# Gathered rows turned by a DMA transpose of 16-bit planes in place of TensorE's transposes

## The chip, the cores and the metric

The kernel runs on one core of a Trainium2 chip. The metric is the device time of one execution in microseconds (us). The engines of the core run their own instruction streams and meet through semaphores: TensorE (PE in the profile; PEld are its weight loads), VectorE (DVE), ScalarE (ACT), GpSimd (POOL) and SyncE (SP), which here only issues DMAs.

## What is computed

Three layers in a row, in float32. First, chunked attention: 4 x 8 heads, 768 positions of width 64, in chunks of 32 queries with 56 local keys and 8 memory keys. Its output, as 3072 rows of 512, is x of a mixture of experts; the result of that goes through a last dense layer.

```python
def _moe_ref(x, w_gate, w_noise, noise, w1, w2):      # x (3072, 512), 8 experts, F = 1024
    noisy_logits = x @ w_gate + np.log1p(np.exp(x @ w_noise)) * noise
    top2 = np.argpartition(-noisy_logits, 2, axis=1)[:, :2]
    ...                                               # softmax over the two: top2_w
    for e in range(8):
        for k in range(2):
            mask = top2[:, k] == e
            h = np.maximum(x[mask] @ w1[e], 0.0)
            out[mask] += top2_w[mask, k, None] * (h @ w2[e])

def _moe2_ref(x, w1, w2, w3, w_out):                  # 512 -> 768 -> 512
    h = np.maximum(np.maximum(x @ w1, x @ w2), x @ w3)
    return h @ w_out
```

## The kernel before

Each engine has one hand-written stream; what stands first in it runs first, and every dependency is a semaphore wait in front of an instruction. There are four stages.

**Attention** goes through 24 tiles of 128 rows (u), double-buffered. SP's loop issues, for each tile, the loads of q and k two tiles ahead (`load_kq`, once the scores that read the buffer are done), the load of v (`load_v`) and the store of the finished rows to `x_rows` in HBM (`store_x`, once `normed` says that they are there), in this order. GpSimd spreads q into a block layout (`spread`, L360). TensorE computes scores (S_ps, L954), turns the probabilities (T_ps) and the finished rows of the tile before (XT_ps, L987), does the gate product (G_ps) and the product with v (O_ps). VectorE finds the maxima and divides by the sums (`norm`, L703, which writes xa), ScalarE takes the exponentials and copies (`low`, `xta_copy`, L486).

**Routing** sorts the 6144 pairs of row and expert into up to 55 tiles of 128 rows, one expert a tile; 53 of them hold rows with this input. Meanwhile the first expert's weights are loaded in 8 pieces of 128x1024 (`raw`) and split by GpSimd into a high part wH and a remainder wL.

**Expert tiles**, t = 0 to 54. GpSimd gathers the tile's 128 rows from `x_rows` by an indirect DMA (`gather`), two to three tiles ahead. TensorE turns them in four transposes (`xg_t`, XG_ps, L1058); ScalarE copies the high part (xTH, L547), VectorE makes the remainder (xTL, L849). TensorE's order in a tile is `h_t(t)`, `xg_t(t + 2)`, `up(t + 1)`, `down(t)`: every product is three matmuls, high by high, high by low, low by high. Between them ScalarE and VectorE turn H_ps into hs and HT_ps into hTH and hTL (L853). For each of the next eight weight stages, ScalarE copies pieces of two chunks to wH (`high_due`, L568), GpSimd subtracts (`low_part`, L390), and SP loads the next chunk into the freed `raw` buffer (`load_w`, L316, which waits for w_split); 32 such pieces fall into the tiles.

**The last layer** gathers the experts' results, adds them and runs the dense layer in groups of four tiles.

Transposes that nobody reads (`keep_warm`) keep TensorE's clock up while it waits: 50 of them, then `xg_t(0)`, then 10, then `xg_t(1)` and `up(0)` at the start of the expert tiles.

Of the kernel before, what the change touches and what calls it, by code (L numbers as in the profile page):

```python
# [9 lines left out]
I32 = mybir.dt.int32  # L10
ACT = mybir.ActivationFunctionType
ALU = mybir.AluOpType
# [42 lines left out]
def build(nc, qT, kW, vW, wgn, noise, weights, out):  # L55
    x_dram = nc.dram_tensor("x_rows", (N, D), F32, kind="Internal").ap()
    y_dram = nc.dram_tensor("y_rows", (ROWS, D), F32, kind="Internal").ap()

    with ExitStack() as ctx:
# [9 lines left out]


# [69 lines left out]
        xg = [sb(f"xg{i}", [P, D], F32, sc) for i in range(2)]  # L140
# [8 lines left out]
        g_more = [sb(f"g_more{i}", [P, D], F32, sc) for i in range(4)]  # L149
        sc.close()  # L150
# [38 lines left out]
        XG_ps = ps("XG_ps", [P, DK, P], sc)  # L189
# [48 lines left out]
        w_landed = [sem(f"w_landed{i}") for i in range(2)]  # L238
        w_high = sem("w_high")
# [5 lines left out]
        xg_T = sem("xg_T")  # L245
# [33 lines left out]
        def _(sp):  # L279
# [32 lines left out]

            def load_w(n, r, j, first=False):
                if not first:
                    sp.wait_ge(w_split, n - 1)
                sp.dma_start(raw[j][:], weights[bass.ds(n, 1)].rearrange("o p c -> (o p) c")).then_inc(w_landed[j], 16)  # L316

            load_w(0, 0, 0, True)
            load_w(1, 0, 1, True)
# [20 lines left out]
        def _(pool):  # L340
# [43 lines left out]


            def low_part(n, j, at):
# [50 lines left out]
            for j in range(2):  # L437
                pool.wait_ge(xg_landed[j], 16 * ((T + 1 - j) // 2))
            pool.wait_ge(xg_T, T)
# [31 lines left out]
        def _(act):  # L471
# [15 lines left out]

            act.wait_ge(const_dve, 2)
# [4 lines left out]
            xta_copy(0, 0, True)  # L493
            exps(2, 0)
            low(2, 0)
            xta_copy(1, 1, True)
            exps(3, 1)
            with act.Fori(0, U // 2 - 2) as i:
                for j in range(2):
                    u = 2 * i + 3 + j  # L500
                    low(u, (1 + j) % 2)
                    xta_copy(u - 1, j)
                    exps(u + 1, j)
            low(U - 1, 1)
            xta_copy(U - 2, 0)
            xta_copy(U - 1, 1)

# [81 lines left out]
            act.dma_start(y_dram[SURE * P:ROWS, :], x_dram[0:ROWS - SURE * P, :]).then_inc(y_filled, 16)  # L589
# [80 lines left out]
        def _(dve):  # L670
# [22 lines left out]
            def norm(u, r, j, first=False):  # L693
# [6 lines left out]
                if not first:  # L700
                    dve.wait_ge(x_stored[j], 16 * r)
# [144 lines left out]

            def xT_low(t, j):
                dve.wait_ge(xTH_ready, t + 1)
                dve.tensor_tensor(xTL[j][:], XG_ps[:], xTH[j][:].bitcast(F32), ALU.subtract).then_inc(xTL_ready, 1)  # L849
# [4 lines left out]

            xT_low(0, 0)
            xT_low(1, 1)
            with dve.Fori(0, (T - 3) // 2) as i:
# [49 lines left out]
            def split_rest(n0, n1):  # L907

                for n in range(n0, n1):
                    at = slice(n * CH % RING, n * CH % RING + CH)  # L910
                    dve.wait_ge(w_landed[n % 2], 16 * (n // 2 + 1))
# [26 lines left out]
        def _(pe):  # L938
# [114 lines left out]
            def xg_t(t, r, j, first=False):  # L1053
                pe.wait_ge(xg_landed[j], 16 * (r + 1))
                if not first:
# [59 lines left out]
            xg_t(1, 0, 1)  # L1115
            up(0, 0, True)
            h_t(0, True)
            xg_t(2, 1, 0)
# [3 lines left out]
            xg_t(3, 1, 1)  # L1122
# [10 lines left out]
            with pe.Fori(0, (T - 3 - (SURE - 2)) // 2) as i:  # L1133
                for j in range(2):
                    t = 2 * i + SURE - 2 + j
                    h_t(t)
                    xg_t(t + 2, i + SURE // 2, j)
                    up_if_any(t + 1, (1 + j) % 2)
                    down_if_any(t, j)
            for t in range(T - 3, T):  # L1140
                h_t(t)
                if t + 2 < T:
                    xg_t(t + 2, (t + 2) // 2, t % 2)
# [139 lines left out]
```

## Time and profile before

| | |
|---|---|
| time, median of 3 runs | 1266.9 us (1266.87 to 1268.27) |
| span of the profiled execution | 1265.9 us |
| TensorE busy | 1213.4 us, 96% |
| VectorE, ScalarE, GpSimd busy | 341.8, 350.0, 344.5 us |
| chain that ended last: TensorE's share | 91% |
| moved by DMA | 123.35 MB, 97 GB/s over the span |

The profile is of one execution; its time is its span, 1265.9 us, and what lies around it. A busy share is an average over stages with different limits, so rows are read stage by stage. "Idle before, releaser" names what ended an engine's wait.

### The profile page before, as it was taken

How to read it: one execution, taken by the hardware profiler on the slowest of the kernel's cores; microseconds unless marked ns; L12 is line 12 of the kernel's file. 1: busy time of each engine (PE TensorE's matmuls, PEld its weight loads, DVE VectorE, ACT ScalarE, POOL GpSimd, SP SyncE). 2: the span in 40 equal slices, each digit the busy share in tenths (PEclk: the TensorE clock that was granted, in tenths of full speed). 3: DMA queues.
4: the chain of work that ended last, by engine and by line, in shares of the span. 5: the costliest groups of instructions: out<-in, count | busy, mean ns of one | idle time of the engine just before them, and what ended most of it. 6: DMA issues, size and time to landing. Idle time of an engine off the chain costs nothing.

```text
span 1265.9 us, 22835 instructions
## 1 busy us (share of the span) xinstructions
PE 1213.4 (96%) x7266; PEld 1016.6 (80%) x7267; DVE 341.8 (27%) x514; ACT 350.0 (28%) x482; POOL 344.5 (27%) x344
## 2 busy tenths in 40 slices
PE   7997399999999999999999999989999999999998
PEld 7886378888888888888888888878888888888887
DVE  5776821111111111111111111134441413232120
ACT  2333013334243342332433323321121111111111
POOL 4445415224152242340342513322120201110000
PEclk9998689999999999999999999989999999999999
DMA  8997215223233132241332413332111111110001
GB/s 273 312 322 238 97 34 182 101 70 106 82 116 108 50 124 83 68 147 41 108 108 75 138 53 107 101 99 70 50 50 50 43 57 34 51 36 24 25 1 67
DMA packets 44468, 123.35 MB, mean 97 GB/s; under 512 B 5808, under 2 KB 5936, under 8 KB 44400
## 3 DMA queue, kind: packets, MB, share of 16 engines
q1 hardware_dynamic: 28512, 80.10, 19.1%
q0 software_dynamic: 8240, 27.01, 7.8%
q10 hardware_dynamic: 7680, 15.73, 3.3%
q8 instruction: 27, 0.44, 0.1%
q14 instruction: 9, 0.07, 0.0%
HBM read 96.34 MB, written 28.31 MB: 98 GB/s over the span
## 4 chain that ended last, share of the span: by engine, by line
PE 91%; DVE 3%; DMA 2%; issue 1%; ACT 1%; POOL 1%; SPq 0%; ACTq 0%; POOLq 0%; DVEq 0%
PE A_ps L1049 8%; PE A_ps L1051 8%; PE A_ps L1050 8%; PE H_ps L1049 8%; PE Y_ps L1049 8%; PE Y_ps L1051 8%; PE H_ps L1051 8%; PE H_ps L1050 8%; PE Y_ps L1050 8%; PE HT_ps L1080 4%; DMA kS<-kW 2%; PE XG_ps L1058 2%; PE C_ps L1051 1%; PE C_ps L1050 1%; PE X_ps L1051 1%; PE X_ps L1050 1%
## 5 line engine op out<-in xcount | busy, mean ns | idle before, releaser
L390 POOL TENSOR_TENSOR wL<-raw,wH 128x1024 f32 (+1 forms) x72 | 171.6, 2401 | 249.8 <-ACT wH L568 247.9
L853 DVE TENSOR_TENSOR hTL<-HT_ps,hTH 128x1024 fp32r<-128x1024 f32 x55 | 67.4, 1225 | 566.6 <-ACT hTH L552 566.6
L1049 PE MATMUL A_ps<-x2TH,wH 128*128 128x512 f32 (+1 forms) x456 | 176.4, 387 | 1.4 <-DVE x2TL L879 1.4
L1051 PE MATMUL A_ps<-x2TH,wL 128*128 128x512 f32 (+1 forms) x456 | 174.3, 382 | 0.0
L1050 PE MATMUL A_ps<-x2TL,wH 128*128 128x512 f32 (+1 forms) x456 | 174.3, 382 | 0.0
L1049 PE MATMUL H_ps<-wH,xTH 128*128 x424 | 171.5, 404 | 1.4 <-issue 1.4
L1049 PE MATMUL Y_ps<-wH,hTH 128*128 x424 | 167.1, 394 | 2.6 <-DVE hTL L853 2.6
L1051 PE MATMUL Y_ps<-wH,hTL 128*128 x424 | 166.3, 392 | 0.0
L1051 PE MATMUL H_ps<-wH,xTL 128*128 x424 | 166.2, 392 | 0.0
L1050 PE MATMUL H_ps<-wL,xTH 128*128 x424 | 164.8, 389 | 0.0
L1050 PE MATMUL Y_ps<-wL,hTH 128*128 x424 | 164.6, 388 | 0.0
L1049 PEld LDWEIGHTS A_ps<-x2TH,wH 128*128 128x128 f32 x456 | 85.6, 188 | 19.5 <-DVE x2TL L879 1.6
L1051 PEld LDWEIGHTS A_ps<-x2TH,wL 128*128 128x128 f32 x456 | 85.6, 188 | 18.7
L1050 PEld LDWEIGHTS A_ps<-x2TL,wH 128*128 128x128 f32 x456 | 85.6, 188 | 17.8
L530 ACT COPY ys<-Y_ps 128x512 f32<-128x512 f32 x53 | 31.1, 587 | 240.0 <-PE Y_ps L1051 240.0
L1049 PEld LDWEIGHTS Y_ps<-wH,hTH 128*128 128x128 f32 x424 | 79.7, 188 | 18.7 <-issue 2.8
L1051 PEld LDWEIGHTS Y_ps<-wH,hTL 128*128 128x128 f32 x424 | 79.6, 188 | 18.6
L1051 PEld LDWEIGHTS H_ps<-wH,xTL 128*128 128x128 f32 x424 | 79.6, 188 | 18.5
L1050 PEld LDWEIGHTS Y_ps<-wL,hTH 128*128 128x128 f32 x424 | 79.6, 188 | 17.7
L1049 PEld LDWEIGHTS H_ps<-wH,xTH 128*128 128x128 f32 x424 | 79.8, 188 | 16.1 <-issue 1.9
L1050 PEld LDWEIGHTS H_ps<-wL,xTH 128*128 128x128 f32 x424 | 79.8, 188 | 15.6
L524 ACT ACTIVATE hs<-H_ps 128x1024 f32<-128x1024 f32 x54 | 55.5, 1028 | 100.3 <-PE H_ps L1051 99.3
(185 smaller groups left out, 1466.9 us busy)
## 6 DMA issues: line engine op xcount, KB each, us to landing
raw<-weights SPq DMA_DIRECT2D x76, 512.0 KB, 3.5
y_rows<-ys ACTq DMA_DIRECT2D x53, 256.0 KB, 2.9
vS<-vW SPq DMA_DIRECT2D x24, 520.0 KB, 5.0
kS<-kW SPq DMA_DIRECT2D x24, 344.0 KB, 4.7
qs<-qT SPq DMA_DIRECT2D x24, 256.0 KB, 3.7
x_rows<-xa SPq DMA_DIRECT2D x24, 256.0 KB, 4.4
out<-raw SPq DMA_DIRECT2D x24, 256.0 KB, 2.0
y_rows<-x_rows ACTq DMA_DIRECT2D x1, 1792.0 KB, 8.8
```

Source lines behind the costliest of these rows:

```text
L390: pool.tensor_tensor(wL[:, bass.ds(at, CH)], raw[j][:], wH[:, bass.ds(at, CH)].bitcast(F32), ALU.subtract).then_inc(w_split, 1)
L524: act.activation(hs[:], H_ps[:], ACT.Relu).then_inc(h_ready, 1)
L530: act.copy(ys[j][:], Y_ps[j][:]).then_inc(y_ready, 1)
L853: dve.tensor_tensor(hTL[:], HT_ps[:], hTH[:].bitcast(F32), ALU.subtract).then_inc(hTL_ready, 1)
L1049: mm(out_, xH, wH_, start=first, stop=False)
L1050: mm(out_, xH, wL_, start=False, stop=False)
L1051: return mm(out_, xL, wH_, start=False, stop=last)
L1058: last = tr(XG_ps[:, k, :], xg[j][:, k * P:(k + 1) * P], ident[:])
L1080: last = tr(HT_ps[:, k, :], hs[:, k * P:(k + 1) * P], ident[:])
```

## The change

The gathered rows are no longer turned by TensorE. A DMA transpose, issued by SP, moves 128x128 blocks of 16-bit elements; a float32 row is therefore kept as two planes, its 512 low halves and then its 512 high halves. ScalarE makes the planes in the attention stage (`planes`) and SP stores those. GpSimd gathers rows of planes, waiting for the transpose that read the buffer; SP transposes all eight blocks in one DMA (`transpose_x`); VectorE puts the halves together again (`x_join`, into xc), and xTH and xTL are made from xc. SP no longer loads the weights (apart from the last two chunks): GpSimd issues each load right behind the subtraction that frees its buffer. The fill of unused rows of `y_rows` reads weights instead of x. In front of the first expert tile TensorE does 50 and 60 warming transposes with no transposes of x between or behind them.

```diff
-    x_dram = nc.dram_tensor("x_rows", (N, D), F32, kind="Internal").ap()
+    x_dram = nc.dram_tensor("x_rows", (N, 2 * D), U16, kind="Internal").ap()
...
+        xp = [sb(f"xp{i}", [P, 2, D], U16, sc) for i in range(2)]
...
-        xg = [sb(f"xg{i}", [P, D], F32, sc) for i in range(2)]
+        xg = [sb(f"xg{i}", [P, 2 * D], U16, sc) for i in range(2)]
...
+        xTp = [sb(f"xTp{i}", [P, 2 * DK, P], U16, sc) for i in range(2)]
+        xc = sb("xc", [P, DK, P], F32, sc)
...
             def store_x(u, j):
-                sp.wait_ge(normed, u + 1)
-                sp.dma_start(x_dram[bass.ds(u * P, P), :], xa[j][:]).then_inc(x_stored[j], 16)
+                sp.wait_ge(x_planes, u + 1)
+                sp.dma_start(x_dram[bass.ds(u * P, P), :], xp[j][:].rearrange("p two c -> p (two c)")).then_inc(x_stored[j], 16)
...
-            with sp.Fori(0, NCH // 2 - 1) as i:
-                for j in range(2):
-                    load_w(2 * i + 2 + j, i + 1, j)
+
+            def transpose_x(t, r, j, first=False):
+                sp.wait_ge(xg_landed[j], 16 * (r + 1))
+                sp.sem_inc(sp_waited, 1)
+                if not first:
+                    sp.wait_ge(x_joined, t - 1)
+                sp.sem_inc(sp_waited, 1)
+                sp.dma_start_transpose(out=xTp[j][:], in_=xg[j][:]).then_inc(xT_landed[j], 16)
...
+            for n in range(POOL_CH + 2, NCH):
+                sp.wait_ge(w_split, n - 1)
+                sp.dma_start(raw[n % 2][:], weights[n]).then_inc(w_last[n % 2], 16)
...
                 pool.tensor_tensor(wL[:, bass.ds(at, CH)], raw[j][:], wH[:, bass.ds(at, CH)].bitcast(F32),
                                    ALU.subtract).then_inc(w_split, 1)
+                pool.wait_ge(w_split, n + 1)
+                apart()
+                pool.dma_start(raw[j][:], weights[bass.ds(n + 2, 1)].rearrange("o p c -> (o p) c")
+                               ).then_inc(w_landed[j], 16)
...
             def gather(t, r, j, first=False):
                 if not first:
-                    pool.wait_ge(xg_landed[j], 16 * r)
-                    pool.wait_ge(xg_T, t - 1)
+                    pool.wait_ge(xT_landed[j], 16 * r)
...
+            def planes(u, r, j, first=False):
+                act.wait_ge(normed, u + 1)
+                if not first:
+                    act.wait_ge(x_stored[j], 16 * r)
+                act.copy(xp[j][:],
+                         xa[j][:].bitcast(U16).rearrange("p (c two) -> p two c", two=2)).then_inc(x_planes, 1)
...
             def xTH_copy(t, j, first=False):
-                act.wait_ge(xg_T, t + 1)
+                act.wait_ge(x_joined, t + 1)
                 if not first:
                     act.wait_ge(l1_done, t - 1)
-                act.copy(xTH[j][:], XG_ps[:]).then_inc(xTH_ready, 1)
+                act.copy(xTH[j][:], xc[:]).then_inc(xTH_ready, 1)
...
-            act.dma_start(y_dram[SURE * P:ROWS, :], x_dram[0:ROWS - SURE * P, :]).then_inc(y_filled, 16)
+            filler = weights.rearrange("n p c -> (n p c)")[0:(ROWS - SURE * P) * D].rearrange("(r d) -> r d", d=D)
+            act.dma_start(y_dram[SURE * P:ROWS, :], filler).then_inc(y_filled, 16)
...
                 if not first:
-                    dve.wait_ge(x_stored[j], 16 * r)
+                    dve.wait_ge(x_planes, u - 1)
...
+            def x_join(t, r, j):
+                dve.wait_ge(xT_landed[j], 16 * (r + 1))
+                dve.wait_ge(xTL_ready, t)
+                dve.tensor_copy(xc[:].bitcast(U16).rearrange("p k (c two) -> p two k c", two=2),
+                                xTp[j][:].rearrange("p (two k) c -> p two k c", two=2)).then_inc(x_joined, 1)
...
                     hT_low(t)
                     xT_low(t + 2, j)
+                    x_join(t + 3, i + 1 + j, 1 - j)
...
-            def xg_t(t, r, j, first=False):
-                pe.wait_ge(xg_landed[j], 16 * (r + 1))
-                if not first:
-                    pe.wait_ge(xTL_ready, t)
-                for k in range(DK):
-                    last = tr(XG_ps[:, k, :], xg[j][:, k * P:(k + 1) * P], ident[:])
-                last.then_inc(xg_T, 1)
...
-            xg_t(0, 0, 0, True)
-            keep_warm(HT_ps[:, 1, :], 10)
+            keep_warm(HT_ps[:, 1, :], 60)
...
                     h_t(t)
-                    xg_t(t + 2, i + 2, j)
                     up(t + 1, (1 + j) % 2)
                     down(t, j)
```

How the instructions stand now. In ScalarE's loop over the attention tiles, before, one tile reads as follows (pD is the copy of the probabilities, xTa that of the turned rows, pr the exponentials):

```order
L480 COPY pD<-T_ps 64x16x32 [waits pv,probs_T]
L486 COPY xTa<-XT_ps 128x512 [waits gated,xta_ps]
L473 REGISTER_ALU
L474 ACTIVATE pr<-pr 128x512 [waits shifted]
L498 REGISTER_ALU
```

and with the change:

```order
L503 COPY pD<-T_ps 64x16x32 [waits pv,probs_T]
L509 COPY xTa<-XT_ps 128x512 [waits gated,xta_ps]
L515 COPY xp<-xa 128x1024 [waits x_stored1,normed]
L496 REGISTER_ALU
L497 ACTIVATE pr<-pr 128x512 [waits shifted]
```

The copy into planes, xp, stands behind xTa of the same rows and ahead of the exponentials of a later tile. In SP's loop over the attention tiles, before, from one store to the next:

```order
L293 ISA [waits normed]
L293 DMA x_rows<-xa 128x512
L283 ISA [waits scores]
L283 DMA qs<-qT 128x512
L284 ISA
L284 DMA kS<-kW 128x688
L289 ISA [waits pv]
L289 DMA vS<-vW 128x1040
```

and with the change:

```order
L304 ISA [waits x_planes]
L304 DMA x_rows<-xp 128x1024
L294 ISA [waits scores]
L294 DMA qs<-qT 128x512
L295 ISA
L295 DMA kS<-kW 128x688
L300 ISA [waits pv]
L300 DMA vS<-vW 128x1040
```

No instruction moved here; the store in front of the loads waits for ScalarE's copy instead of `norm`. In VectorE's loop over the expert tiles, with the change, one tile reads:

```order
L895 TENSOR_TENSOR hTL<-HT_ps,hTH 128x1024 [waits hTH_ready]
L890 REGISTER_ALU
L891 TENSOR_TENSOR xTL<-xc,xTH 128x512 [waits xTH_ready]
L884 ISA
L886 COPY xc<-xTp 128x2x512 [waits xTL_ready,xT_landed1]
```

The last row is new: the join, which waits for the transpose of the tile after the one whose xTL stands before it, and behind which the next tile's hTL stands.

## Rows read from the trace of the kernel before

**Rows 1.** Busy time by stage: from:to, length, engines, PEclk, DMA share, GB/s.

```profile
30.00:108.00 78.00, 73.56 (x1421) 69.67 (x1422) 55.84 (x108) 30.48 (x54) 31.18 (x54) 1.00 0.93 316
150.00:176.00 26.00, 22.17 (x117) 16.42 (x117) 13.43 (x35) 1.39 (x3) 3.89 (x7) 0.67 0.08 23
176.00:837.00 661.00, 654.52 (x3191) 545.92 (x3191) 98.09 (x108) 231.40 (x279) 211.63 (x167) 1.00 0.30 96
```

**Rows 2.** Chain that ended last, in two expert tiles: start us, us, what.

```profile
208.63 0.87 PE HT_ps L1080 x8
...
220.94 0.87 PE HT_ps L1080 x8
221.82 0.44 PE XG_ps L1058 x4
```

**Rows 3.** Timeline of SP's issues: start us, us, engine line op out<-in.

```profile
1.32 0.42 SPq L284 DMA_DIRECT2D kS<-kW  x1
...
17.18 0.36 SPq L284 DMA_DIRECT2D kS<-kW  x1
...
83.86 0.33 SPq L284 DMA_DIRECT2D kS<-kW  x1
...
87.16 0.36 SPq L293 DMA_DIRECT2D x_rows<-xa  x1
...
91.38 0.35 SPq L293 DMA_DIRECT2D x_rows<-xa  x1
...
92.80 0.33 SPq L284 DMA_DIRECT2D kS<-kW  x1
...
101.13 0.43 SPq L284 DMA_DIRECT2D kS<-kW  x1
```

**Rows 4.** Timeline of the other engines around these issues, attention stage.

```profile
4.68 0.61 POOL L360 TENSOR_SCALAR qD<-qs 64x512 f32<-64x512 f32 x1 [1.31 <-DMA kS<-kW]
...
21.47 0.61 POOL L360 TENSOR_SCALAR qD<-qs 64x512 f32<-64x512 f32 x1 [2.72 <-DMA kS<-kW]
...
85.88 1.20 PE L954 MATMUL S_ps<-kS,qD 128*64 128x64 f32 x32 [0.23 <-POOL qD L360]
86.30 0.69 DVE L703 TENSOR_TENSOR xa<-O_ps,rden 128x512 f32<-128x512 f32 x1 [0.21 <-DVE rden L698]
88.26 0.58 ACT L486 COPY xTa<-XT_ps 128x512 f32<-128x512 f32 x1
88.64 0.61 POOL L360 TENSOR_SCALAR qD<-qs 64x512 f32<-64x512 f32 x1 [2.14 <-DMA kS<-kW]
90.19 1.20 PE L954 MATMUL S_ps<-kS,qD 128*64 128x64 f32 x32 [0.15 <-POOL qD L360]
```

**Rows 5.** Groups by line: line engine op shapes xcount, busy us, mean ns, idle before.

```profile
L853 DVE TENSOR_TENSOR hTL<-HT_ps,hTH 128x1024 fp32r<-128x1024 f32 x55 | 67.4, 1225 | 566.6 <-ACT hTH L552 566.6
...
L568 ACT CAST wH<-raw 128x1024 f32 x64 | 64.0, 1047 | 39.5 <-issue 39.5
```

**Rows 6.** Timeline of the step from routing to the first expert tile.

```profile
165.72 6.80 PE L944 MATMUL HT_ps<-ident 128*128 128x128 f32 x50
...
167.72 1.20 POOL L412 DMA_INDIRECT xg<-x_rows,ix  x1 [0.98 <-POOL ix L409]
...
176.33 0.49 PE L1049 MATMUL H_ps<-wH,xTH 128*128 x1 [1.12 <-issue]
```

**Rows 7.** DMA issues: out<-in, engine, count, KB each, median us to landing.

```profile
raw<-weights SPq DMA_DIRECT2D x76, 512.0 KB, 3.5
...
y_rows<-x_rows ACTq DMA_DIRECT2D x1, 1792.0 KB, 8.8
xg<-x_rows,ix POOLq DMA_INDIRECT x55, 4.4
```

**Rows 8.** Timeline of GpSimd in an expert tile that carries a weight piece.

```profile
214.51 4.78 POOL L390 TENSOR_TENSOR wL<-raw,wH 128x1024 f32 x2 [6.51 <-ACT wH L568]
...
220.23 0.99 POOL L412 DMA_INDIRECT xg<-x_rows,ix  x1 [0.81 <-POOL ix L409]
```

More of the change, by code:

```diff
@@ L10 @@
 I32 = mybir.dt.int32
+U16 = mybir.dt.uint16
 ACT = mybir.ActivationFunctionType
@@ L67, in ps @@
             return scope.enter_context(nc.psum_tensor(name, shape, F32))
+        sc = ExitStack()
+        sb("under_slots", [P, RING + W], F32, sc)
+        xp = [sb(f"xp{i}", [P, 2, D], U16, sc) for i in range(2)]
+        sc.close()
         wH = sb("wH", [P, RING], F32R)
@@ L188, in build @@
         Y_ps = [ps(f"Y_ps{i}", [P, D], sc) for i in range(2)]
-        XG_ps = ps("XG_ps", [P, DK, P], sc)
         sc.close()
@@ L238, in build @@
         w_landed = [sem(f"w_landed{i}") for i in range(2)]
+        w_last = [sem(f"w_last{i}") for i in range(2)]
         w_high = sem("w_high")
@@ L244, in build @@
         xg_landed = [sem(f"xg_landed{i}") for i in range(2)]
-        xg_T = sem("xg_T")
+        x_planes = sem("x_planes")
+        xT_landed = [sem(f"xT_landed{i}") for i in range(2)]
+        x_joined = sem("x_joined")
+        sp_waited = sem("sp_waited")
         xTH_ready = sem("xTH_ready")
@@ L311, in _ @@
             load_v(U - 1, 1)
-            def load_w(n, r, j, first=False):
-                if not first:
[L315 to L319, printed above, removed]
             for u in range(U - 3, U):
                 store_x(u, u % 2)
-            with sp.Fori(0, NCH // 2 - 1) as i:
-                for j in range(2):
-                    load_w(2 * i + 2 + j, i + 1, j)
+            def transpose_x(t, r, j, first=False):
[5 more added lines that the diff above has]
+                sp.dma_start_transpose(out=xTp[j][:], in_=xg[j][:]).then_inc(xT_landed[j], 16)
+            transpose_x(0, 0, 0, True)
+            transpose_x(1, 0, 1, True)
+            with sp.Fori(0, (T - 3) // 2) as i:
+                for j in range(2):
+                    transpose_x(2 * i + 2 + j, i + 1, j)
+            transpose_x(T - 1, (T - 1) // 2, 0)
+            for n in range(POOL_CH + 2, NCH):
+                sp.wait_ge(w_split, n - 1)
+                sp.dma_start(raw[n % 2][:], weights[n]).then_inc(w_last[n % 2], 16)
             def store_o(u, j):
@@ L383, in _ @@
                                      ).then_inc(wide_iotas, 1)
+            for j in range(2):
+                pool.dma_start(raw[j][:], weights[j]).then_inc(w_landed[j], 16)
             def low_part(n, j, at):
@@ L437, in _ @@
             for j in range(2):
-                pool.wait_ge(xg_landed[j], 16 * ((T + 1 - j) // 2))
-            pool.wait_ge(xg_T, T)
+                pool.wait_ge(xT_landed[j], 16 * ((T + 1 - j) // 2))
             pool.wait_ge(y_filled, 16)
@@ L493, in _ @@
             xta_copy(0, 0, True)
+            planes(0, 0, 0, True)
             exps(2, 0)
@@ L496, in _ @@
             xta_copy(1, 1, True)
+            planes(1, 0, 1, True)
             exps(3, 1)
@@ L502, in _ @@
                     xta_copy(u - 1, j)
+                    planes(u - 1, i + 1, j)
                     exps(u + 1, j)
@@ L505, in _ @@
             xta_copy(U - 2, 0)
+            planes(U - 2, U // 2 - 1, 0)
             xta_copy(U - 1, 1)
+            planes(U - 1, U // 2 - 1, 1)
             act.wait_ge(r_abs, 1)
@@ L844, in _ @@
             step(tt(wt[:, 1], wt[:, 0], m_s[:, 5], ALU.mult))
+            def x_join(t, r, j):
[3 more added lines that the diff above has]
+                                xTp[j][:].rearrange("p (two k) c -> p two k c", two=2)).then_inc(x_joined, 1)
             def xT_low(t, j):
                 dve.wait_ge(xTH_ready, t + 1)
-                dve.tensor_tensor(xTL[j][:], XG_ps[:], xTH[j][:].bitcast(F32), ALU.subtract).then_inc(xTL_ready, 1)
+                dve.tensor_tensor(xTL[j][:], xc[:], xTH[j][:].bitcast(F32), ALU.subtract).then_inc(xTL_ready, 1)
             def hT_low(t):
@@ L853, in hT_low @@
                 dve.tensor_tensor(hTL[:], HT_ps[:], hTH[:].bitcast(F32), ALU.subtract).then_inc(hTL_ready, 1)
+            x_join(0, 0, 0)
             xT_low(0, 0)
+            x_join(1, 0, 1)
             xT_low(1, 1)
+            x_join(2, 1, 0)
             with dve.Fori(0, (T - 3) // 2) as i:
@@ L910, in split_rest @@
                     at = slice(n * CH % RING, n * CH % RING + CH)
-                    dve.wait_ge(w_landed[n % 2], 16 * (n // 2 + 1))
+                    if n < POOL_CH + 2:
+                        dve.wait_ge(w_landed[n % 2], 16 * (n // 2 + 1))
+                    else:
+                        dve.wait_ge(w_last[n % 2], 16)
                     dve.wait_ge(w_split, n)
@@ L1051, in mm3 @@
                 return mm(out_, xL, wH_, start=False, stop=last)
-            def xg_t(t, r, j, first=False):
-                pe.wait_ge(xg_landed[j], 16 * (r + 1))
-                if not first:
-                    pe.wait_ge(xTL_ready, t)
-                for k in range(DK):
-                    last = tr(XG_ps[:, k, :], xg[j][:, k * P:(k + 1) * P], ident[:])
-                last.then_inc(xg_T, 1)
             def up(t, j, first=False):
@@ L1121, in _ @@
             h_t(1)
-            xg_t(3, 1, 1)
             up(2, 0)
@@ L1136, in _ @@
                     h_t(t)
-                    xg_t(t + 2, i + SURE // 2, j)
                     up_if_any(t + 1, (1 + j) % 2)
```

4 lines of the change are left out of this document (removed).

## Prediction

> **What bounds the kernel now.** I read the stages first, then the chain that ended last, then one stage's queue. Two stages matter. From 176 to 837 us the expert tiles run: TensorE is busy 654.52 of 661 us at a granted clock of 1.00, its 2.4 GHz level, while the DMA engines are 30% busy [rows 1], so work taken off TensorE there comes off the time if nothing else arrives late. The chain shows the tiles 12.31 us apart (208.63 to 220.94), each opening with eight transposes of h in 0.87 us, 0.109 each; the four transposes of x behind them took 0.44 [rows 2], at 0.109 each 0.435. The rest of a tile is 12.31 - 0.87 - 0.44 = 11.00 us of products, 5.50 in `up` and 5.50 in `down`.
>
> From 30 to 108 us the attention tiles run. No engine is full there (TensorE 73.56 of 78 us), but the DMA engines are 93% busy at 316 GB/s [rows 1]. Here one has to follow SP's queue and the engines that it waits for together [rows 3, 4]. A load of kS goes out at 83.86; GpSimd starts spreading q at 88.64, 4.78 us later; the scores of that tile end at 90.19 + 1.20 = 91.39, 2.75 us after the spread began; then the buffer is free, and SP issues store, qs and the next kS (92.80). One turn serves two tiles, since there are two buffers, and the 19 steps from 17.18 to 101.13 average 4.418 us a tile. The reader is to see one more thing: the store ahead of these loads goes at 87.16, 0.17 us after `norm` ended (86.30 + 0.69 = 86.99), and the scores for which the load waits ended at 85.88 + 1.20 = 87.08. Both waits end together. The store has no slack in this queue: if it goes later, the next loads go later.
>
> **The change part by part.**
>
> *TensorE's transposes of x go.* 55 groups of four; the first two belong to the start of the stage, below. 53 x 0.435 = **-23.1 us**, if everything that replaces them stays hidden.
>
> *The planes.* ScalarE now copies each tile of x into two planes of 128x512 16-bit values, and the store waits for that copy. The copy stands behind xTa on ScalarE. xTa of the tile ended at 88.26 + 0.58 = 88.84 [rows 4]. The nearest row for 1024 elements a partition from SBUF to SBUF on ScalarE is 1047 ns [rows 5]; below, the 0.58 of xTa for half the elements bounds it, above, twice 1.05 if 16-bit elements two apart ran at half speed; I take 1.05, the row with this many elements. The store then goes at 88.84 + 1.05 + 0.17 = 90.06 instead of 87.16, **2.9 us later**, and that is 2.98 after the scores' end at 87.08. ScalarE itself has room (busy 30.48 of 78 us [rows 1]; 24 more us fit).
>
> What is queued behind the waiting store are qs and kS for the tile two further on, then vS. From store to kS SP took 1.42 us (91.38 to 92.80 [rows 3]). So a turn of two tiles becomes 2.98 + 1.42 + l + 2.75 = 7.15 + l, where l is the time from a kS issue to the spread that waits for it. Now l is 4.78 on loaded DMA engines. With longer turns their load falls. The first load, with one qs ahead of it, has l = 4.68 - 1.32 = 3.36; the load at 17.18, with a store, a qs and a vS ahead, has 21.47 - 17.18 = 4.29 [rows 3, 4]. In the new pattern the store and qs are ahead and vS has drained, so I take the middle, l = 3.8: a turn of 10.95, 5.475 a tile. The sum over the stage: the first held-back load, that of 17.18, goes 2.9 late, 19 steps cost 19 x (5.475 - 4.418) = 20.1, and the last load lands 4.78 - 3.8 = 1.0 sooner: **+22.0 us**. Each 0.1 us of l is worth about 1 us of time. At l = 3.36 it is +17.4, at 4.29 +27.1, at 4.78 (nothing gained) +32.3; copying planes in 0.58 takes 9.5 x 0.47 = 4.5 off each.
>
> *The first tile.* TensorE's first 50 warming transposes end at 165.72 + 6.80 = 172.52; the 10 that came later are now 60, with no transposes of x around them. 60 x 0.109 brings TensorE to 179.1, and the register loads ahead of the first product showed as 1.12 us of issue [rows 6]: `up(0)` at 180.2 instead of 176.33, **+3.9**. Beside it, the first gather is issued at 167.72, lands about 4.4 later [rows 7], and is followed by the DMA transpose (X), the join, xTH and xTL. The trace has no DMA transpose. It has loads of 512 KB landing in 3.5 us, gathers of the same 256 KB in 4.4, and a copy of 1792 KB in 8.8 [rows 7]; 3.5 and 8.8 are my ends for X, and I take 5, near the gather. The join copies 1024 elements, at most 1225 ns by DVE's nearest row of that length [rows 5]; copy and subtraction of half that length take some 1.3 more. 172.1 + X + 2.6 is 179.7 at X = 5, just under TensorE's own 180.2; at X = 8.8 the start costs +7.2.
>
> *The steady tiles.* POOL's subtractions of one weight piece run 214.51 to 219.29 and the next gather is issued at 220.23, 11.6 us into the tile that began at 208.63 [rows 2, 8]. Two weight loads now stand before it; GpSimd spent 0.99 us on a gather's issue [rows 8], so I charge 2.0 and the gather lands at 11.6 + 2.0 + 4.4 = 18.0 into the tile. It feeds a join that DVE runs ahead of hTL two tiles later, and `down` there starts 2 x 11.87 + 0.87 + 5.50 = 30.1 into it. Join, hTL and semaphores take 2.75, so the transpose stays hidden up to X = 30.1 - 18.0 - 2.75, some 9.4 us. If that cover is gone, DVE sits in the join's wait with hTL behind it, and TensorE waits for hTL. DVE, at 98.09 of 661 us, has room for the join, POOL for the issues (211.63 of 661) [rows 1].
>
> On X the Trainium skill's page "VectorE: DVE Perf Modes", section The three transpose paths, gives 1309 ns for one 128x128 16-bit block by DMA; eight in a row would be an estimated 10.5 us, over this limit, and the rival of late transposes below would hold. The Trainium skill's page "Advanced Engine Details and Errata", section X-Bar Transpose (TRN2), holds such DMAs as fast as plain ones, by which X would lie by the gather and the sum would stay. No row here decides between them.
>
> *The rest* costs nothing: 8 weight loads issued by GpSimd in the routing stage, 8 x 0.99, where it is busy 3.89 of the 26 us from 150 to 176 [rows 1]; the fill of y that reads weights instead of x; the last two weight loads, which wait as before.
>
> **Sum:** -23.1 + 22.0 + 3.9 = +2.8 on the profiled span of 1265.9; the median of the runs, 1266.9, lies 1.0 above it, so 1269.7, in round figures 1270.
>
> **The rivals.**
>
> *Faster: the DMA engines answer sooner.* The stage lengthens by 10.5 l - 17.9 (the working above, solved for l), which equals the 19.2 of gain left after the first tile at l = 3.53; below it the kernel is faster. If the emptier queues return l to the first load's 3.36 and the copy comes near 0.58, the sum is 17.4 - 4.5 + 3.9 - 23.1, some -6 us: 1260. For it: 3.36 is a real row. Against it: that load had no store ahead. Further out, the late store may not hold the loads at all; then only -23.1 + 3.9 remains, 1248. Against that stands the store's 87.16 beside the scores' 87.08.
>
> *Loads no quicker.* l stays at 4.78 or the planes cost more: +13 to +22, 1280 to 1289. For it: kS landed slowly even at 17.18, when the queue was short.
>
> *The transposes arrive late.* At X = 10.4, 1 us over the limit, two tiles take 1 us more: 0.5 a tile in the 32 tiles that carry a weight piece, 16 us, and some 5 more at the first tile, on top of the sum: 1291. It decides from X = 9.4 on; the longest copy in [rows 7] is short of it. GpSimd's own issues bring the limit nearer: each us that a weight load's issue takes beyond the 0.99 charged puts the gather 2 us later, so at 3 us an issue X must be under 5.4. DVE's wait would stand in the join, TensorE's before `down`. Beyond 12 us a tile would take as long as a transpose, far outside my range.
>
> **How the numbers follow.** My forecast, attention slower by about what the tiles gain, l from 3.36 to 4.29, 1265 to 1275: 0.50. Sooner loads, 1260: 0.18. Store not binding, 1248: 0.06. Loads no quicker: 0.12. Late transposes, by themselves or through late gathers: 0.14. The range 1259 to 1285 leaves out the store not binding and most of the late transposes, 0.2 together with the ends of the others. A measurement of this kernel can tell about 0.2%, 2.5 us. Faster by more: 0.26 (the first two faster cases and an edge of mine); same: 0.25, about half of mine, l below 3.77; slower: 0.49.
>
> **What would show it.** After: tiles 11.87 apart; kS issues 5.3 to 5.7 apart instead of 4.39, each store just after a planes copy of about 1.05; the DMA share in attention down to about 0.75; `up(0)` about 4 after its old place relative to the routing stage's end; no wait of TensorE on hTL. Wrong if the kS issues stay below 5.2 apart (faster), if stores precede nothing that waits (much faster), or if DVE idles in the join while TensorE waits (slower).

## The result, and the profile after

The changed kernel takes 1283.72 us, the median of 5 runs (1274.33 to 1286.28), beside 1268.27 for the kernel before on the same chip (1266.87 to 1268.75): a ratio of 1.0106, 95% interval 1.0073 to 1.0139. It is slower. The profiled execution is the shortest of the five, 1274.33 with a span of 1272.6, so its trace explains 6.7 us of span (1272.6 against 1265.9), and the other 9 need an account of their own.

From the top of the page, the engines' busy time, and TensorE's granted clock in 40 equal slices of the span (each digit in tenths of its 2.4 GHz level):

```profile
PE 1197.5 (94%) x7096; PEld 1002.3 (79%) x7097; DVE 411.2 (32%) x569; ACT 373.0 (29%) x506; POOL 399.3 (31%) x418
PEclk9998669999999999999999999989999999999999
```

TensorE does 15.9 us less work than before, in a span that is longer. Windows by stage, which answer to [rows 1] (after the length: TensorE, its weight loads, VectorE, ScalarE, GpSimd, then granted clock, DMA share, GB/s):

```profile
30.00:118.00 88.00, 71.05 (x1339) 67.26 (x1336) 52.49 (x101) 43.58 (x68) 28.76 (x49) 0.98 0.81 269
181.00:206.00 25.00, 25.00 (x154) 20.44 (x152) 10.81 (x32) 1.46 (x3) 5.39 (x8) 0.71 0.22 46
206.00:837.00 631.00, 626.32 (x2954) 519.20 (x2953) 157.12 (x159) 229.94 (x276) 259.11 (x231) 1.00 0.44 122
```

The attention stage has lost what made it tight: the DMA share is 0.81 in place of 0.93, and TensorE is busy 0.81 of the time in place of 0.94. In the expert tiles TensorE is still full, with a DMA share of 0.44 in place of 0.30. The chain there shows h's transposes 11.88 us apart, beside 12.31 in [rows 2]:

```profile
225.59 0.87 PE HT_ps L1121 x8
237.47 0.87 PE HT_ps L1121 x8
```

SP's issues in the attention stage, beside [rows 3]: one turn, and the first and the last of the same 19 steps.

```profile
18.93 0.64 SPq L295 DMA_DIRECT2D kS<-kW  x1
...
65.62 0.36 SPq L304 DMA_DIRECT2D x_rows<-xp  x1
66.52 0.34 SPq L294 DMA_DIRECT2D qs<-qT  x1
67.05 0.33 SPq L295 DMA_DIRECT2D kS<-kW  x1
...
119.80 0.44 SPq L295 DMA_DIRECT2D kS<-kW  x1
```

And the other engines around that turn, beside [rows 4]:

```profile
61.63 1.20 PE L1003 MATMUL S_ps<-kS,qD 128*64 128x64 f32 x32 [0.96 <-POOL qD L379]
64.40 1.05 ACT L515 COPY xp<-xa 128x1024 uint16<-128x1024 uint16 x1
70.31 0.61 POOL L379 TENSOR_SCALAR qD<-qs 64x512 f32<-64x512 f32 x1 [3.15 <-DMA kS<-kW]
```

Read them as one turn. The scores end at 61.63 + 1.20 = 62.83, and qs could go then. The store ahead of it waits until the planes are there, 64.40 + 1.05 = 65.45, and goes at 65.62; kS follows at 67.05, and the spread that waits for it starts at 70.31, 3.26 us later, one of the quicker ones (3.63 on average over the 15 loads from 30.80 to 103.08). From 18.93 to 119.80 the 19 steps average 5.309 us, beside 4.418.

The first tile, beside [rows 6], in the timelines of all engines:

```profile
192.03 13.94 PE L993 MATMUL HT_ps<-ident 128*128 128x128 f32 x110
193.95 1.16 POOL L436 DMA_INDIRECT xg<-x_rows,ix  x1 [0.90 <-POOL ix L433]
197.72 1.34 SPq L332 DMA_TRANSPOSE xTp<-xg  x1
201.53 0.76 DVE L886 COPY xc<-xTp 128x1024 uint16<-128x1024 uint16 x1 [2.08 <-DMA xTp<-xg]
203.03 0.69 DVE L891 TENSOR_TENSOR xTL<-xc,xTH 128x512 fp32r<-128x512 f32 x1 [0.74 <-ACT xTH L582]
205.84 0.47 PE L1098 MATMUL H_ps<-wH,xTH 128*128 x1
```

From the transpose's issue to the join's start is 201.53 - 197.72 = 3.81 us. xTL is ready at 203.72, but TensorE warms until 205.97.

That leaves a stage that the rows ahead of the prediction hardly show: routing, between the last gate product and the first product of the token table. VectorE's timeline in it:

```profile
145.15 2.49 DVE L794 TENSOR_TENSOR R<-R,hm 128x192 f32<-128x192 f32 x1
147.67 0.62 DVE L795 TENSOR_REDUCE m_s<-R 128x24 f32<-128x192 f32 x1
148.32 1.60 DVE L796 TENSOR_TENSOR oh<-hm,m_s 128x192 f32<-128x192 f32 x1
149.95 2.48 DVE L799 SCALAR_TENSOR_TENSOR R<-oh,R 128x192 f32<-128x192 f32 x1
```

GpSimd's timeline beside it, with the split of a weight piece (wH, then wL) and the load that it now issues:

```profile
145.08 2.34 POOL L411 TENSOR_TENSOR wL<-raw,wH 128x1024 fp32r<-128x1024 f32 x1 [0.18 <-POOL wH L420]
148.01 0.60 POOL L415 DMA_DIRECT2D raw<-weights  x1 [0.59 <-POOL wL L411]
148.65 1.06 POOL L420 TENSOR_SCALAR wH<-raw 128x1024 fp32r<-128x1024 f32 x1
149.89 2.34 POOL L411 TENSOR_TENSOR wL<-raw,wH 128x1024 fp32r<-128x1024 f32 x1 [0.18 <-POOL wH L420]
```

And two of its subtractions in the kernel before:

```profile
129.88 2.34 POOL L390 TENSOR_TENSOR wL<-raw,wH 128x1024 fp32r<-128x1024 f32 x1 [0.19 <-POOL wH L395]
133.63 2.34 POOL L390 TENSOR_TENSOR wL<-raw,wH 128x1024 fp32r<-128x1024 f32 x1 [0.18 <-POOL wH L395]
```

From one subtraction to the next GpSimd now takes 145.08 to 149.89, 4.81 us; in the kernel before they came some 3.7 us apart. The difference is the new load: 0.60 for its issue and 0.59 of wait for the subtraction ahead of it. VectorE's steps on 192 elements last as long as they must to end with GpSimd's: the one that starts at 145.15 ends at 147.64, the subtraction at 147.42; the next ones end at 149.92, beside the end of GpSimd's 1.06 at 149.71, and at 152.43, beside 152.23. None of these steps waits for GpSimd by a semaphore, and the profile shows no wait, only long instructions.

The ends of the routing stage in the two kernels, before and then changed: the last gate product and the products of the token table.

```profile
118.44 1.89 PE L993 MATMUL G_ps<-wg,xTa 128*128 128x16 f32 x8 [0.67 <-ACT xTa L486]
152.62 13.30 PE L1042 MATMUL G_ps<-onehot_t,onehot_r 128*128 128x110 bf16 x48 [4.79 <-DVE onehot_r L805]
...
137.49 1.79 PE L1042 MATMUL G_ps<-wg,xTa 128*128 128x16 f32 x8 [0.68 <-ACT xTa L509]
178.93 13.29 PE L1091 MATMUL G_ps<-onehot_t,onehot_r 128*128 128x110 bf16 x48 [10.22 <-DVE onehot_r L841]
```

Put together for every kernel run here, from the timelines of the profiled executions (us); the kernels below the second row are those of the experiments:

| kernel | last gate ends | from there to the first table product | from there to the first `hs` | span |
|---|---|---|---|---|
| before | 120.3 | 32.3 | 29.5 | 1265.9 |
| changed | 139.3 | 39.7 | 32.7 | 1272.6 |
| changed, again | 142.1 | 39.5 | 32.1 | 1274.9 |
| store two tiles back | 120.9 | 39.9 | 32.4 | 1258.4 |
| before, late store | 137.1 | 33.7 | 30.2 | 1285.9 |
| before, GpSimd's loads | 119.3 | 39.6 | 30.4 | 1274.3 |
| SP's loads | 148.5 | 34.9 | 32.8 | 1277.6 |
| both repairs | 121.1 | 34.5 | 32.1 | 1253.1 |
| both, 42 transposes | 119.5 | 34.8 | 30.6 | 1248.0 |
| both, 42, loads in order | 116.6 | 33.6 | 31.6 | 1244.8 |
| five transposes in attention | 136.9 | 39.9 | 33.5 | 1272.7 |
| seven transposes in attention | 136.7 | 40.0 | 33.5 | 1272.6 |
| GpSimd quiet in routing | 141.9 | 20.4 | (waits for splits) | 1299.8 |

The changed kernel against before: +19.0 in attention, +7.4 in routing, +3.2 at the first tile, together 29.5 at the first `hs` (211.6 against 182.1), and from there to the end 22.8 less.

Not all of the 19.0 is the store's. In three traces of kernels with the late store the granted clock is 1.00 over the whole stretch from 20 to 130 us (the late store alone, and five and seven transposes in attention's gaps); there the last gate ends at 136.7 to 137.1, 16.4 to 16.7 us after that of the kernel before. In the changed kernel's trace the clock is 0.95 in that stretch, and the last gate ends 2.2 to 2.6 us later still.

### The profile page after: what moved, and what is told of

Read it like the earlier page. It is cut to its first block, busy times and chain, and to the rows that moved or that the text cites. A ratio compares the mean times of both kernels' runs of the same rounds, so it can differ in the third digit from the quotient of the medians.

```text
span 1272.6 us, 22846 instructions
## 1 busy us (share of the span) xinstructions
PE 1197.5 (94%) x7096; PEld 1002.3 (79%) x7097; DVE 411.2 (32%) x569; ACT 373.0 (29%) x506; POOL 399.3 (31%) x418
## 4 chain that ended last, share of the span: by engine, by line
PE 88%; DVE 3%; DMA 3%; ACT 2%; issue 2%; POOL 1%; SPq 1%; ACTq 0%; POOLq 0%
PE A_ps L1098 8%; PE A_ps L1100 8%; PE A_ps L1099 8%; PE Y_ps L1100 8%; PE H_ps L1100 8%; PE H_ps L1098 8%; PE Y_ps L1098 8%; PE H_ps L1099 8%; PE Y_ps L1099 8%; PE HT_ps L1121 4%; DMA kS<-kW 3%; PE S_ps L1003 1%; PE C_ps L1100 1%; PE X_ps L1100 1%; PE C_ps L1099 1%
## 5 line engine op out<-in xcount | busy, mean ns | idle before, releaser
L886 DVE COPY xc<-xTp 128x1024 uint16<-128x1024 uint16 x55 | 62.1, 1130 | 197.7 <-DMA xTp<-xg 195.5
```

Of the source, the lines that this page charges most:

```text
L886: dve.tensor_copy(xc[:].bitcast(U16).rearrange("p k (c two) -> p two k c", two=2), xTp[j][:].rearrange("p (two k) c -> p two k c", two=2)) ...
```

## The experiments

My theory was three separate causes: the store's wait holds SP's loads (attention); GpSimd's own issues stretch its splits, and these hold VectorE (routing); and a granted clock that falls in attention's new gaps (the spread of the runs).

**The changed kernel again**, for a second trace.

> The changed kernel once more, unchanged, for a second trace and a base on this chip. Runs so far lie between 1274 and 1286, and the profiled one was the shortest. Theory: where a run is longer, the attention stage is longer, because TensorE's granted clock falls there after its gaps (S_ps of 1.6 to 2.0 us in place of 1.2 stood in the first trace), so that a longer profiled run shows more than 113.9 us from the 19th-last to the last kS load issued on that trace's pattern, and tiles of 11.87 as before. Rival: the routing stage or the tile stage is longer (tiles above 11.9 us).

1280.37 us median of 4 (1276.62 to 1286.13), 1.0087 of before (1.0053 to 1.0122). The profiled run, 1276.62, is 2.3 us longer than the first; its last gate ends 2.8 us later and its routing stage is the same. So here the difference lies in attention, where the granted clock from 30 to 118 us is 0.94, beside 0.98 in the first trace, as the theory says. The mean over the whole run, 0.975 beside 0.973, does not show it, and the profile again fell on the shortest run.

**The store two tiles back.** Only SP's order changes (and the lines ahead of and behind the loop that go with it):

```diff
-                    u = 2 * i + 1 + j
+                    u = 2 * i + 3 + j
                     load_kq(u + 2, (1 + j) % 2)
                     load_v(u + 1, j)
-                    store_x(u - 1, j)
+                    store_x(u - 2, (1 + j) % 2)
```

> Only SP's order in the attention loop changes: x of two tiles back is stored after the loads, so that a store's wait for ScalarE's planes is over when SP comes to it. Theory (the store's wait holds the next qS and kS loads): steps between kS loads fall from 5.31 to 4.4 to 4.6 us, the attention stage gets 15 to 20 us shorter, the time falls by as much to about 1255 to 1268; the routing stage stays at 39 to 40 us from the last gate to the first table product. Rival (ScalarE's copy itself, or the planes' transfer, holds the turn): steps stay above 5.1 us, and the time within 4 us of the changed kernel.

1259.52 us median (1258.04 to 1262.33), 0.991 of before (0.9881 to 0.9939). Its timeline of SP in attention:

```profile
66.59 0.33 SPq L295 DMA_DIRECT2D kS<-kW  x1
69.03 0.33 SPq L300 DMA_DIRECT2D vS<-vW  x1
69.64 0.35 SPq L304 DMA_DIRECT2D x_rows<-xp  x1
70.19 0.33 SPq L294 DMA_DIRECT2D qs<-qT  x1
...
101.58 0.48 SPq L295 DMA_DIRECT2D kS<-kW  x1
```

ScalarE's timeline there, a copy into planes:

```profile
67.46 1.05 ACT L520 COPY xp<-xa 128x1024 uint16<-128x1024 uint16 x1
```

And a window of its attention stage, engines, granted clock and DMA share:

```profile
30.00:100.00 70.00, 63.10 (x1238) 60.00 (x1237) 48.82 (x94) 41.34 (x63) 27.43 (x47) 1.00 0.95 312
```

The planes are ready at 68.51, the store goes at 69.64, once vS is out, and waits for nothing; the DMA share is back at 0.95. The last kS goes at 101.58, and the last gate ends at 120.9, beside 120.3 in the kernel before. The copy of 1.05 us is still made for every tile. So the copy and the planes' transfer cost next to nothing in this stage by themselves (0.5 us); the place of one wait in SP's queue costs the rest of the 19 us, the falls of the clock in the gaps included.

**The late store alone**, in the kernel before: ScalarE makes the planes (nothing reads them), and the store of x waits for them.

```diff
             def store_x(u, j):
-                sp.wait_ge(normed, u + 1)
+                sp.wait_ge(x_planes, u + 1)
...
                     xta_copy(u - 1, j)
+                    planes(u - 1, i + 1, j)
```

> The kernel before with one part of the change: ScalarE makes the planes after its copy of xTa, and SP's store waits for them, but still stores x itself; nothing reads the planes. Theory: steps between kS loads rise from 4.42 to about 5.3 us, the attention stage gets 17 to 20 us longer, the routing and tile stages stay, so the time is 1284 to 1290 beside 1268 before. Rival (it is the planes' layout or the later transposes that cost): steps at most 4.6 us and at most 5 us more.

1295.07 us median (1287.94 to 1302.24), 1.0207 of before (1.0168 to 1.0246): more than the 1284 to 1290 foreseen. In the profiled run, the shortest, kS steps average 5.2 us, the last gate ends 16.7 us later, and the span is 20.0 longer. The chain of waits between 60 and 80 us, by line, has ScalarE's copy on it with a tenth of the time:

```profile
by line: DMA kS<-kW 35.5%; POOL qD L367 12.2%; PE S_ps L973 12.0%; ACT xp L499 10.6%; issue 9.1%; PE T_ps L984 5.9%; SPq L300 4.4%; SPq L290 4.1%; PE XT_ps L1006 3.9%; POOLq L369 0.9%; SPq L291 0.7%; POOLq L364 0.5%; ACT xTa L493 0.5%; POOL
```

The cause is confirmed from the other side. The median lies a further 7 us above this run; the other three runs have lower mean clocks (0.962 to 0.975, beside 0.980), which is the spread, below.

**SP loads pieces 0 to 7 again**, GpSimd from piece 8 on.

```diff
+            for n in range(2, EC):
+                sp.wait_ge(w_split, n - 1)
+                sp.dma_start(raw[n % 2][:], weights[n]).then_inc(w_first[n % 2], 16)
...
-                low_part(n, n % 2, n * CH)
+                low_part(n, n % 2, n * CH, n + 2 >= EC)
```

> The changed kernel, with the weight pieces 0 to 7 loaded by SP again, as before, and GpSimd issuing only from piece 8 on. Theory (GpSimd's own issue of each load, and its wait for the split ahead of it, stretches its chain from about 3.7 to 4.8 us a piece; its subtractions then lie beside VectorE's routing steps for longer, and VectorE is held by them): splits 3.6 to 3.8 us apart again, the stretch from the last gate to the first table product falls from 39.6 to 32 to 34 us, the time by 6 to 8 us to 1273 to 1275 beside some 1281. Rival (the late attention end or something else lengthens the routing stage): the stretch stays at 39 to 40 us and the time within 3 us of the changed kernel.

1276.83 us median of 10 (1269.23 to 1280.47), 1.0036 of before (1.0015 to 1.0057). Most splits are 3.65 us apart again, and the routing stage falls to 34.9; not to the 32 to 34 foreseen. GpSimd waits 4.74 us there for piece 2, which SP now loads behind its last stores of x, and still issues two loads inside the stage; putting both right (the last version below) brought it to 33.6. The gain in time, 3.5 to 6.9 us against the two medians of the changed kernel, which were taken on other chips, is about the stage's 4.7; the time foreseen was 1273 to 1275. The profiled run has a disturbed attention stage, to which I return.

**GpSimd's loads alone**, in the kernel before.

```diff
+                if load:
+                    pool.wait_ge(w_split, n + 1)
+                    apart()
+                    pool.dma_start(raw[j][:], weights[bass.ds(n + 2, 1)].rearrange("o p c -> (o p) c")
+                                   ).then_inc(w_first[j], 16)
...
-                low_part(n, n % 2, n * CH)
+                low_part(n, n % 2, n * CH, n + 2 < EC)
```

> The kernel before with one part of the change: GpSimd issues the weight pieces 0 to 7, SP the rest as before. Theory: splits 4.8 us apart, the stretch from the last gate to the first table product rises from 32.3 to 39 to 40 us, and the time from 1269 to 1275 to 1277. Rival (it takes the changed attention stage or the planes as well): the stretch stays below 34 us and the time within 2 us of 1269.

1275.77 us median of 8 (1273.07 to 1277.5), 1.0042 of before (1.0027 to 1.0057): 5.4 us more, a little under what was foreseen; the routing stage is 39.6, with nothing else of the change in place. GpSimd's loads in that stage, as one group:

```profile
L396 POOL DMA_DIRECT2D raw<-weights x6 | 3.5, 586 | 4.0 <-POOL wL L391 4.0
```

Six loads take 3.5 us to issue and 4.0 of waiting for the split ahead of them: 7.5, beside the 7.3 that the stage grew.

**GpSimd quiet in routing**: in the changed kernel its splits of pieces 0 to 7 start only after the table products.

```diff
+            pool.wait_ge(r_table, 1)
             for n in range(EC):
```

> The changed kernel, where GpSimd starts its splits of pieces 0 to 7 only after the table products, so that it is silent beside VectorE's routing steps; the first tile then waits for the splits, so the whole time says nothing. Theory (a two-input VectorE operation beside GpSimd's subtraction ends only when that ends): R steps take 0.36 us each in place of up to 2.49, oh 0.36 in place of 1.60, ohs 0.56 in place of 2.69; added up over the rows of the changed kernel 18 to 19 us less, so 20 to 22 us from the last gate to the first table product in place of 39.6. Rival (VectorE's steps are longer for the clock or their own waits): over 35 us.

The stage takes 20.4 us, in the one run made. The same steps of VectorE:

```profile
147.03 0.36 DVE L795 TENSOR_TENSOR R<-R,hm 128x192 f32<-128x192 f32 x1
147.42 0.62 DVE L796 TENSOR_REDUCE m_s<-R 128x24 f32<-128x192 f32 x1
148.07 0.36 DVE L797 TENSOR_TENSOR oh<-hm,m_s 128x192 f32<-128x192 f32 x1
148.46 0.36 DVE L800 SCALAR_TENSOR_TENSOR R<-oh,R 128x192 f32<-128x192 f32 x1
```

So even the kernel before loses 12 us here to GpSimd's splits beside VectorE (32.3 against 20.4), and the change made it 19. Which steps are held shows best where one subtraction of GpSimd lies beside three steps in a row, in the kernel with both repairs and 42 transposes (below):

```profile
124.64 2.35 POOL L419 TENSOR_TENSOR wL<-raw,wH 128x1024 fp32r<-128x1024 f32 x1 [0.18 <-POOL wH L429]
124.70 0.35 DVE L791 TENSOR_TENSOR R<-R,G_ps 128x192 f32<-128x192 f32 x1
125.08 0.62 DVE L801 TENSOR_REDUCE m_s<-R 128x24 f32<-128x192 f32 x1
125.74 1.46 DVE L802 TENSOR_TENSOR R<-R,m_s 128x192 f32<-128x192 f32 x1
```

The step with one operand in PSUM (G_ps) takes 0.35 and the reduction 0.62, as long as with GpSimd silent; the step with two operands in SBUF ends at 127.20, 0.21 after the subtraction. The Trainium skill's page "SBUF — State Buffer", section Who interferes with whom, says this: a VectorE instruction with two inputs in SBUF, or one in a mode that uses two ports, and a GpSimd instruction that reads SBUF exclude each other for their whole length, and reductions never contend. The traces agree in three kinds: two SBUF inputs 2.49 beside a subtraction and 0.36 without, one input in PSUM 0.35 and a reduction 0.62 either way. In which mode an instruction ran no trace shows; a VectorE step of one input and 8 elements took 2.30 at 164.36 in the changed kernel's trace, beside a subtraction, and 0.17 with GpSimd silent.

**Both repairs**, and then **42 in place of 60 warming transposes**, and then **the loads in order** (SP loads piece 2 ahead of the last two stores, GpSimd issues pieces 8 and 9 behind its eighth split).

```diff
-            keep_warm(HT_ps[:, 1, :], 60)
+            keep_warm(HT_ps[:, 1, :], 42)
...
                 store_x(u, u % 2)
+                if u == U - 3:
+                    sp.wait_ge(w_split, 1)
+                    sp.dma_start(raw[0][:], weights[2]).then_inc(w_first[0], 16)
```

> The store two tiles back and SP's loads of pieces 0 to 7 together. Theory (two separate costs that add): 20 to 22 us from the store, 6 to 8 from the loads: 1250 to 1255, below both kernels. Rival (with attention shorter again, the splits reach VectorE's steps at another place, or the two overlap): 1256 to 1260.

> The same with 42 in place of 60 warming transposes ahead of the first tile. In the first trace the first tile's xTL was ready 2.2 us before the 110 transposes ended (203.7 and 206.0, 0.125 us each). Theory: the first product starts 1.5 to 2.3 us sooner, the time is 1.5 to 2.3 us below the kernel with 60. Rival (the transposes' data come later, or the shorter warming leaves the granted clock at its lower level for the first tile): within 1 us, or slower.

> The kernel with both repairs and 42 transposes, where SP loads piece 2 ahead of the last two stores of x, and GpSimd issues pieces 8 and 9 only after its eighth split. Theory (GpSimd's chain, late by some 2.5 us at piece 2 and by 1.4 at piece 7 in the kernel with 42, sets how long VectorE is held): the stretch from the last gate to the first table product falls from 34.8 to 32 to 33 us, the time by 1.5 to 2.5 us to about 1250. Rival (VectorE has passed its blocked steps by then): within 1 us of the kernel with 42.

1254.35 us (1251.33 to 1254.83), 0.9862 of before (0.9842 to 0.9882): the two costs add. With 42 transposes 1252.24 (1250.29 to 1255.59), 0.9862 (0.984 to 0.9884): the ratio is the same and the two ranges overlap, so a gain is not shown, though in the traces the stretch from the table to `hs` is 1.5 us shorter, as foreseen. With the loads in order 1248.8 (1245.78 to 1249.78), 0.9828 (0.9807 to 0.985). Its routing stage is 1.2 us shorter, less than the 2 foreseen; the last gate ends 2.8 us sooner in its trace, which the edit doesn't explain.

This version beats both kernels: the DMA transpose pays once its side work is off the queues that are waited for.

**Transposes in attention's gaps**: the changed kernel with five, then seven transposes of the identity behind each P V.

```diff
                     pvs(u, i + 1, j)
+                    keep_warm(R_ps[:, 0:P], 5)
```

> The changed kernel with five 128x128 transposes of the identity on TensorE (some 0.75 us) behind each P V of the attention loop, where TensorE waits about 1.0 us of each 5.3 for kS. Theory that the changed kernel's spread comes from the granted clock falling in these gaps: runs lie within 3 us of each other near 1273 to 1276, and no S_ps takes over 1.3 us between 30 and 110. Rival (the gaps don't matter to the clock, or the spread arises elsewhere): the same spread and a median within 4 us of the changed kernel's; if the transposes reach into the path, up to 24 x 0.75 = 18 us more.

> The changed kernel with seven transposes in place of the five behind each P V of the attention loop (some 1.05 us, about all of TensorE's gap). In the runs so far a longer run of one kernel went with a lower mean granted clock (0.960 at 1284, 0.973 at 1273; with five transposes 0.972 at 1279 to 1281, 0.980 at 1275). Theory (the clock falls in some stretches of the attention loop because TensorE waits there): clocks of 0.974 or more, all runs at 1271 to 1278. Rival (the fall does not follow from the waits): clocks and times as with five or with none, up to 1283.

With five: 1278.19 median of 10 (1272.8 to 1282.89), 1.0064 of before (1.0043 to 1.0085); with seven: 1275.23 median of 6 (1274.16 to 1283.1), 1.0052 (1.0025 to 1.0079). A window of attention with seven:

```profile
30.00:120.00 90.00, 85.82 (x1482) 79.40 (x1481) 53.68 (x103) 44.85 (x68) 30.23 (x52) 1.00 0.80 268
```

Two windows of attention in the profiled run of the kernel with SP's loads:

```profile
70.00:80.00 10.00, 8.06 (x160) 7.60 (x156) 6.06 (x12) 5.02 (x9) 3.51 (x6) 1.00 0.84 275
80.00:90.00 10.00, 7.99 (x127) 7.74 (x125) 4.44 (x11) 3.79 (x6) 3.51 (x6) 0.71 0.68 230
```

And in the same run TensorE's timeline, one tile's scores:

```profile
89.03 1.98 PE L1007 MATMUL S_ps<-kS,qD 128*64 128x64 f32 x32
```

In that run the granted clock was 1.00, the 2.4 GHz level, between 70 and 80 us and 0.71 on average in the ten after, with TensorE waiting a fifth of the time ahead of the fall; the 32 products of a tile's scores took 1.98 in place of 1.20. Its last gate ended at 148.5 in place of 139.3: 9 us, the size of the gap between the first profiled run and the median. Over the runs, span goes roughly with the mean granted clock of the whole run: of the changed kernel's nine, one is at 0.974 or more (0.975, span 1274.9), and the four with spans above 1281 are at 0.960 to 0.967. With five transposes six of ten are at 0.974 or more, with seven four of six (spans 1272.4 to 1274.1), and the other two, at 0.973, take 1277.7 and 1281.4. In the kernels whose attention is tight again, all 16 runs are at 0.974 or more, and they spread by 3.5 to 5.3 us. So the falls came with the gaps, and with work in the gaps low mean clocks were rarer. It didn't end them: the expectations (all runs within 3 us of each other with five, all below 1278 with seven) both failed, and a gain in time is not shown, since the intervals against before overlap that of the changed kernel (1.0053 to 1.0122 on the chip of the run with five). That the gaps cause the spread is likely, then, but not shown. Why one execution has a fall and the next has none stays open.

## Why the prediction was right, and where it was off

The forecast was 1270 with a range of 1259 to 1285 and slower as the likeliest sign; 1283.7 lies inside, near the upper end, and the sign is right. That it lies inside is in part luck. Its own band of 1265 to 1275 was missed, and the upper part of the range stood for loads no quicker and for late transposes, neither of which came; two terms that the sum lacked, the last two below, filled it. By its steps:

- *TensorE's transposes of x go*, -23.1: 22.8 us were gained from the first `hs` to the end. Right.
- *The planes*, +22.0: +19.0. The mechanism is the predicted one, shown from both sides by the two store experiments. Within it the copy takes 1.05 as assumed, and the store goes 2.79 after the scores' end, not 2.98. A turn of 2 x 5.309 less 2.79, 1.42 and 2.75 leaves 3.66 for l, below the 3.8 taken. So the 19 steps cost 16.9, not 20.1, and the first held-back load goes 1.75 late (18.93 against 17.18), not 2.9; but the stretch from the last kS to the last gate got 0.3 longer (19.5 against 19.2), not 1.0 shorter: the last two loads waited 5.5 and 5.7 us for their spread. Some 2.4 of the 19.0 went with the falls of the clock, which the sum did not have.
- *The first tile*, +3.9: +3.2. The warming transposes, not the data, set the start, as predicted; the data were ready 2.2 us ahead of TensorE, since the transpose took 3.8, not 5. The 110 warming transposes took 13.94, so the 60 about 7.1 in place of 6.5, and the 1.12 of issue ahead of the first product was not there.
- *The steady tiles* hidden: TensorE waits for hTL 3.0 us in all, in one wait, beside one of 2.6 before. Right. VectorE does sit in the join's wait, 193 us in all between 206 and 837 and up to 9.5 at a time, yet TensorE does not wait for what stands behind it. Of the two statements on X, the trace follows the second: 3.8 us for the transpose stands beside a gather of the same bytes in 3.77 (193.95 to 197.72) and plain transfers of 256 KB that landed in 2.0 to 4.3 in the median, while 10.5, an estimate worked out from the page "VectorE: DVE Perf Modes" of the Trainium skill, is far off for eight blocks in one DMA.
- *"The rest costs nothing"* is **the step that failed**. The eight loads issued by GpSimd were costed against a window, 150 to 176 us, in which GpSimd has nearly nothing to do. They aren't issued there but between the splits, in the 30 us ahead of it, where GpSimd was busy 20.71 of 33 us (120 to 153) and holds VectorE's steps. They cost 7.4 us in the trace, and by themselves 5.4 us of median time.
- The prediction took every run to be like the profiled one. With attention's gaps the mean granted clock varies from run to run, and the median lies 9.4 us above the profiled run; the kernel before agreed with itself to 1.9 us on that chip (over 9 to 17 runs on other chips, to 6.7 to 7.5). That term was not in the sum.

Worked again with these numbers, 19.0 + 7.4 + 3.2 - 22.8 = 6.8 on the profiled span (6.7 measured), and the remainder up to the median goes with the lower mean clocks of the other runs, as far as their spans and the two traces of attention tell. Without the routing term the profiled span would have been 0.6 us below that of before: level, a little under the forecast's +2.8. The stretch behind the first `hs` varies by up to 4.4 us between the profiled runs of the kernels with the transposes taken off (1061.0 to 1065.4, without the run with GpSimd quiet): some 2 us of it between the first `hs` and the last copy of Y (629.3 to 631.4), some 2.7 behind that (431.6 to 434.3). No run here explains it.

## What to carry to other kernels

A new wait in an in-order queue costs what stands behind it: here the same store, put where its data are ready when the queue comes to it, turned 11 us lost into 10 gained on one chip. When an engine is given an issue, price it in the stage where that issue is made, and ask who runs in step with that engine there, even with no semaphore between the two: here a short VectorE step that ended just behind GpSimd's instruction was being held by it, with no wait in the profile. And where a change opens gaps on TensorE, look at the granted clock and at more than one run.

## What the runs showed of the hardware

- One DMA transpose of 128x1024 16-bit elements, SBUF to SBUF, took 3.81 us from issue to the start of the instruction waiting for it, as long as the gather of as many bytes; the 55 of a run landed 3.1 us after their issue in the median, in the three traces that give it. Its issue holds SP for 1.23 us in the median (1.34 in the first), where a plain one takes 0.33 to 0.36.
- VectorE's two-input steps beside a GpSimd subtraction took up to 2.49 us in place of 0.36; a reduction (0.62) and a step with one input in PSUM (0.35) took no longer beside one. With GpSimd silent the whole routing stage takes 20.4 us in place of 39.7.
- GpSimd's issue of one plain load took 0.59 us, and its wait for its own subtraction ahead of it another 0.59 (0.67 on average over the six loads in the kernel before).
